# Sink attention in query halves of 64, with the probabilities scaled before the transpose

## What was changed

A block of 128 queries is computed as two halves of 64. The first half sees the 128 keys before its own block and the first 64 of its own, the second its own block and the last 64 of the one before, each with the 4 sinks: 196 columns for every block, in place of 260 (256 and 128 for the first two). A step's scores are eight matmuls of 64 by 64 weights in place of two of 64 by 128. The first 128 columns are transposed as one tile, the 64 others and the sinks as a second one, so that no side transposes are left. Values are multiplied for a group in 14 matmuls (12 where the group holds the first block) of 64 or 128 columns, with a second array of values, laid out by halves with the sinks, loaded by DMA. The probabilities are multiplied with the inverse denominators before the transpose, three tiles of a group by GpSimd and one by VectorE, and the output is copied from PSUM by ScalarE. The lag of the transposes grows from 2 to 4 steps, that of the values' product from 4 to 6, and the ring of probabilities from 6 to 12. The values are loaded ahead of the next keys and queries, and VectorE puts the masks together from two bands.

```diff
-    T_LAG, D_LAG, S_LAG, V_LAG, X_LAG = 2, 2, 4, 4, 6
+    D_LAG, T_LAG, V_LAG, X_LAG = 2, 4, 6, 6
...
             def load_body(it):
                 for b in range(BATCH):
-                    if b == 0 or not isinstance(it, int) or it < HEAD_PAIRS - 1:
-                        load_pair(it + b, 1 - b)
...
+                    sp.dma_start(half_values[b][:, :, :],
+                                 v_halves[b, bass.ds(it, 1), :, :].rearrange("a p n -> (a p) n")
+                                 .rearrange("p (n d) -> p n d", n=2 * NB)).then_inc(v_loaded[b], 16)
+                    if b == 0 or not isinstance(it, int) or it < HEAD_PAIRS - 1:
+                        load_pair(it + b, 1 - b)
...
-                pool.tensor_copy(inverse[:, group_slot(k), :, :].rearrange("p k (h d) -> p (k h) d", h=2),
-                                 denominator[:, group_slot(k), :, :].rearrange("p k h -> p (k h)").unsqueeze(2)
-                                 .to_broadcast([P, 4, DH])).then_inc(widened, 1)
+            def scale(it, k):
+                pool.wait_ge(inverted, groups(it, k) + 1)
+                pool.sem_inc(scale_begun, 1)
+                for j, heads in ((0, 2), (1, 1)):
+                    tile = probs[:, ring(k + j), 0:heads, :]
+                    pool.tensor_tensor(tile, tile, denominator[:, group_slot(k), j, 0:heads].unsqueeze(2).to_broadcast([P, heads, WIDTH]),
+                                       ALU.mult).then_inc(scaled, 1)
...
+            def outs_to_x(it, k):
+                act.wait_ge(out_ready, groups(it, k) + 1)
+                flat = x_all[:, :, :].rearrange("p j t -> p (j t)")
+                at = (it + k // BODY) * TOKENS + PAIR(k) * SEQ + BLOCK(k) * P
+                act.activation(flat[:, at:at + 2 * P], outs_at(k), ACT.Copy).then_inc(x_copied, 1)
...
-            def normalise(it, k):
-                dve.wait_ge(out_ready, groups(it, k) + 1)
...
+            def scale_last(it, k):
+                dve.wait_ge(inverted, groups(it, k) + 1)
+                dve.tensor_scalar(probs_at(k + 1, 1), probs_at(k + 1, 1), denominator[:, group_slot(k), 1, 1:2], None, op0=ALU.mult
+                                  ).then_inc(last_scaled, 1)
...
                 for h in range(2):
-                    pe.matmul(scores_at(k, h, 0, WIDTH[i]), queries(b, h, i), keys(b, h, i), start=True, stop=True
+                    before = own_keys(b, h, max(i - 1, 0))
+                    pe.matmul(half_scores_at(k, h, 0, 0, P), queries(b, h, i, 0), before, start=True, stop=True)
+                    pe.matmul(half_scores_at(k, h, 1, 0, P), queries(b, h, i, 1), own_keys(b, h, i), start=True, stop=True)
+                for h in range(2):
+                    low = raw[b][h * DH:(h + 1) * DH, KEY_AT[i] - SINKS:KEY_AT[i] + HALF]
+                    pe.matmul(half_scores_at(k, h, 0, P, WIDTH), queries(b, h, i, 0), low, start=True, stop=True)
+                    pe.matmul(half_scores_at(k, h, 1, P, WIDTH), queries(b, h, i, 1), tail_keys(b, h, i), start=True, stop=True
                               ).then_inc(scores_ready, 1)
...
+                pe.wait_ge(scaled, 2 * g + k % 2 + 1)
+                if k % 2:
+                    pe.wait_ge(last_scaled, g + 1)
                 for h in range(2):
...
+                    at = transposed_at(k)[:, 2 * h * P:2 * (h + 1) * P]
+                    pe.transpose(at[:, 0:P], probs_at(k, h)[:, 0:P], identity[:, :])
+                    last = pe.transpose(at[0:TAIL, P:2 * P], probs_at(k, h)[:, P:WIDTH], identity[:, :])
                 last.then_inc(transposed, 1)
...
+                if i:
                     for h in range(2):
+                        pe.matmul(out_at(k, h, 0, 1), values[b][:, i - 1, heads[h]], whole_T(k, h, 0), start=True, stop=False)
+                tail(0, 2 * i, start=i == 0)
+                for h in range(2):
+                    pe.matmul(out_at(k, h, 1, 3), values[b][:, i, heads[h]], whole_T_of_both(k, h), start=True, stop=False)
+                tail(1, max(2 * i - 1, 1), stop=False)
+                tail(2, 2 * i + 2)
+                for h in range(2):
+                    pe.matmul(out_at(k, h, 3, 4), values[b][:, i + 1, heads[h]], whole_T(k + 1, h, 1), start=True, stop=False)
+                last = tail(3, 2 * i + 1)
+                last.then_inc(out_ready, 1)
```

More of the change, by code:

```diff
@@ L84, in score_runs, with half_plan, local_sink_attention_and_two_ffns @@
     return runs
-def paired_plan(n_blocks, sinks):
-    segs, starts, columns, at = [], [], [], {}
+def half_plan(n_blocks, sinks):
+    width = P + P // 2 + sinks
+    columns, key_at = list(range(sinks)), []
     for block in range(n_blocks):
[L91 to L113, removed]
+        key_at.append(len(columns))
+        columns += list(range(block * P, (block + 1) * P))
+        columns += list(range(sinks))
+    return width, key_at, columns
+def local_sink_attention_and_two_ffns(nc, qk, v, v_halves, w1, w2, out, n_sink, window):
     BATCH, HEAD_PAIRS, _, QK = qk.shape
@@ L133, in local_sink_attention_and_two_ffns @@
     SINKS = attention_plan(NB, n_sink, window)[0][-1][-1][1]
-    SEG, KEY_START, KEY_COLUMNS = paired_plan(NB, SINKS)
+    WIDTH, KEY_AT, KEY_COLUMNS = half_plan(NB, SINKS)
+    HALF = P // 2
+    TAIL = HALF + SINKS
     KC = len(KEY_COLUMNS)
     assert QK == KC + SEQ
[L137 to L146, removed]
+    PROBS_RING = 12
+    MASKS = min(NB, 3)
     BODY = BATCH * NB
     ALL_STEPS = HEAD_PAIRS * BODY
-    FIRST_KEYS = [(0 if i == 0 else KEY_START[2 * i - 1] + WIDTH[2 * i - 1], KEY_START[2 * i + 1] + WIDTH[2 * i + 1])
-                  for i in range(3)]
-    T_LAG, D_LAG, S_LAG, V_LAG, X_LAG = 2, 2, 4, 4, 6
+    FIRST_KEYS = [(0 if i == 0 else KEY_AT[2 * i], KEY_AT[2 * i + 2] if i < 2 else KC) for i in range(3)]
+    D_LAG, T_LAG, V_LAG, X_LAG = 2, 4, 6, 6
     assert BODY % PROBS_RING == 0 and BODY % 4 == 0 and NB % 2 == 0
@@ L207, in local_sink_attention_and_two_ffns @@
         values = [attn(f"values{b}", [P, NB, P], F32) for b in range(2)]
-        sink_values = [attn(f"sink_values{b}", [P, 2, P], F32) for b in range(2)]
+        half_values = [attn(f"half_values{b}", [TAIL, 2 * NB, P], F32) for b in range(2)]
         zeros = attn("zeros", [P, BANK], F32R)
-        masks = attn("masks", [P, len(MASK_AT), WMAX], F32)
+        masks = attn("masks", [P, MASKS, WIDTH], F32)
+        bands = attn("bands", [P, 2, P], F32)
         identity = place("identity", [P, P], F32, at_identity)
-        probs = attn("probs", [P, PROBS_RING, WMAX, 2], F32)
-        probs_T = attn("probs_T", [P, 4, 2, 2 * P], F32)
-        sides = attn("sides", [P, 2, 3 * P], F32)
+        probs = attn("probs", [P, PROBS_RING, 2, WIDTH], F32)
+        probs_T = attn("probs_T", [P, 4 * 4 * P + 2 * P], F32)
         neg_max = attn("neg_max", [P, PROBS_RING, 2], F32)
@@ L232, in transposed_at, with own_keys @@
[L232 to L246, removed]
+        def own_keys(b, h, i):
+            return raw[b][h * DH:(h + 1) * DH, KEY_AT[i]:KEY_AT[i] + P]
@@ new lines, in tail_keys, with queries, scores_at, half_scores_at @@
+        def tail_keys(b, h, i):
+            end = KEY_AT[max(i - 1, 0)] + P + SINKS
+            return raw[b][h * DH:(h + 1) * DH, end - TAIL:end]
+        def queries(b, h, i, half):
+            at = KC + i * P + half * HALF
+            return raw[b][h * DH:(h + 1) * DH, at:at + HALF]
+        psum = ctx.enter_context(nc.psum_tensor("psum", [P, 8, BANK], F32))
+        def scores_at(k, h):
+            return psum[:, 2 * h + k % 2, 0:WIDTH]
+        def half_scores_at(k, h, half, lo, hi):
+            return psum[half * HALF:(half + 1) * HALF, 2 * h + k % 2, lo:hi]
@@ new lines, in probs_at, with transposed_at, probs_T_at, whole_T @@
+        def probs_at(k, h):
+            return probs[:, ring(k), h, :]
+        def transposed_at(k):
+            return psum[:, 4 + k % 2, :]
+        def probs_T_at(k):
+            return probs_T[:, k % 4 * 4 * P:(k % 4 + 1) * 4 * P]
+        def whole_T(k, h, half):
+            at = (k % 4 * 4 + 2 * h) * P + half * HALF
+            return probs_T[:, at:at + HALF]
+        def whole_T_of_both(k, h):
+            at, apart = (k % 4 * 4 + 2 * h) * P + HALF, 4 * P - HALF
+            return probs_T[:, at:at + 2 * apart].rearrange("p (k c) -> p k c", k=2)[:, :, 0:HALF]
@@ L248, in local_sink_attention_and_two_ffns, with tail_T, out_at, outs_at @@
+        def tail_T(k, h, half):
+            at = (k % 4 * 4 + 2 * h + 1) * P + half * HALF
+            return probs_T[0:TAIL, at:at + HALF]
+        def out_at(k, h, lo, hi):
+            return psum[h * DH:(h + 1) * DH, 6 + group_slot(k), lo * HALF:hi * HALF]
+        def outs_at(k):
+            return psum[:, 6 + group_slot(k), 0:2 * P]
         keys_loaded = [sem(f"keys_loaded{i}") for i in range(3)]
@@ L273, in local_sink_attention_and_two_ffns @@
         inverted = sem("inverted")
-        widened = sem("widened")
-        widen_begun = sem("widen_begun")
+        scaled = sem("scaled")
```

(135 more changed lines are left out.)

139 lines of the change are left out of this document (47 added, 92 removed).

## The program it belongs to

```python
is_sink = pos[None, :] < 4
rel = pos[:, None] - pos[None, :]
scores = np.where(is_sink | ((rel >= 0) & (rel < 128)), q @ k.T / 8, -1e9)
a = np.exp(scores - max(scores))
a = a / (sum(a) + 1e-9)
x = (a @ v), heads side by side                 # 1536 x 512
h = x @ w_in;  g = h * clip(h + 3, 0, 6) / 6;  x = g @ w_out
h = x @ w_in2; out = (h * sigmoid(1.702 * h)) @ w_out2
```

## Where the time went without the edit

| | us |
|---|---|
| median of 3 runs (lowest, highest) | 605.57 (604.99, 605.83) |
| the profiled execution's own time | 605.78 |
| its span | 604.0 |
| TensorE busy | 596.1 (99%) |
| VectorE, ScalarE, GpSimd busy | 410.5, 273.4, 168.8 |
| granted TensorE clock | 0.999 |

### Its profile

One profiled execution on the slowest core, in us unless ns is written; L12 is line 12 of the kernel. 1 busy time (PEld: TensorE's weight loads), 2 busy tenths in 40 slices (PEclk: granted clock), 3 DMA queues, 4 the chain that ended last, 5 costly groups with the idle time before them and its releaser, 6 DMA issues.

```text
span 604.0 us, 11151 instructions
## 1 busy us (share of the span) xinstructions
PE 596.1 (99%) x4089; PEld 529.1 (88%) x4089; DVE 410.5 (68%) x813; ACT 273.4 (45%) x587; POOL 168.8 (28%) x180
## 2 busy tenths in 40 slices
PE   8999999999999999999999999999999999999997
PEld 6878779898898989999898989999898999989896
DVE  5778996779896464765556987899755457644543
ACT  6778774456454232532324745456423234322322
POOL 3245441879910000000000797894000000000000
PEclk9999999999999999999999999999999999999999
DMA  7633281587876354453634568778637445455501
GB/s 237 229 124 141 95 334 36 193 296 252 309 311 229 138 193 173 151 215 132 231 123 157 191 222 287 259 282 309 229 139 261 174 157 211 135 212 209 214 29 70
DMA packets 16568, 119.09 MB, mean 197 GB/s; under 512 B 1936, under 2 KB 2832, under 8 KB 10384
## 3 DMA queue, kind: packets, MB, share of 16 engines
q1 hardware_dynamic: 16096, 118.20, 54.2%
q10 hardware_dynamic: 432, 0.39, 0.2%
HBM read 86.08 MB, written 32.51 MB: 196 GB/s over the span
## 4 chain that ended last, share of the span: by engine, by line
PE 89%; DVE 5%; issue 3%; ACT 2%; POOL 1%; DVEq 0%; ACTq 0%
PE psum L1030 12%; PE psum L1032 12%; PE psum L1031 12%; PE psum L1073 7%; PE psum L1072 7%; PE psum L1074 7%; PE psum L1067 6%; PE psum L1068 6%; PE psum L1069 6%; PE psum L960 4%; PE psum L1000 3%; PE psum L971 3%; DVE gated L902 1%; PE psum L1005 1%; POOL up_split L542 1%
## 5 line engine op out<-in xcount | busy, mean ns | idle before, releaser
L1030 PE MATMUL psum<-x_split,up_split 128*128 128x256 f32 x672 | 190.9, 284 | 0.5 <-POOL up_split L542 0.4
L1032 PE MATMUL psum<-x_split,up_split 128*128 128x256 f32 x672 | 190.1, 283 | 0.0
L1031 PE MATMUL psum<-x_split,up_split 128*128 128x256 f32 x672 | 190.1, 283 | 0.0
L1030 PEld LDWEIGHTS psum<-x_split,up_split 128*128 128x128 f32 x672 | 128.8, 192 | 4.9 <-POOL up_split L542 2.8
L1031 PEld LDWEIGHTS psum<-x_split,up_split 128*128 128x128 f32 x672 | 128.8, 192 | 1.6
L1032 PEld LDWEIGHTS psum<-x_split,up_split 128*128 128x128 f32 x672 | 128.8, 192 | 0.0
L542 POOL TENSOR_TENSOR up_split<-up_raw,up_split 128x512 fp32r<-128x512 f32 (+1 forms) x32 | 38.6, 1225 | 190.3 <-ACT up_split L633 190.3
L884 DVE TENSOR_TENSOR hidden<-psum,hidden 128x512 f32<-128x512 f32 x48 | 33.0, 687 | 77.5 <-PE psum L1032 77.5
L695 ACT ACTIVATE gated<-hidden,one_half 128x512 f32<-128x512 f32 x48 | 32.5, 719 | 100.2 <-DVE hidden L895 100.2
L1067 PE MATMUL psum<-gated_split,down_split 128*128 128x512 f32 x192 | 75.0, 391 | 0.0
L1068 PE MATMUL psum<-gated_split,down_split 128*128 128x512 f32 x192 | 75.0, 391 | 0.0
(11 more groups left out here) (80 smaller groups left out, 902.9 us busy)
## 6 DMA issues: line engine op xcount, KB each, us to landing
up_split<-kept_up SPq DMA_DIRECT2D x32, 1792.0 KB, 7.4
kept_up<-up_split SPq DMA_DIRECT2D x16, 1792.0 KB, 6.6
up_raw<-w SPq DMA_DIRECT2D x16, 512.0 KB, 8.6
down_raw<-w SPq DMA_DIRECT2D x16, 512.0 KB, 9.4
raw<-qk SPq DMA_DIRECT2D x7, 900.0 KB, 4.6
values<-v_keys SPq DMA_DIRECT2D x8, 384.0 KB
out<-y_stage SPq DMA_DIRECT2D x12, 256.0 KB, 8.6
raw<-qk SPq DMA_DIRECT2D x2, 194.0 KB, 4.1
```

The costliest lines, as they stand in the source:

```text
L1030: pe.matmul(product_at(q), w_high, x_high, start=d == 0, stop=False)
L1031: pe.matmul(product_at(q), w_high, x_low, start=False, stop=False)
L1032: last = pe.matmul(product_at(q), w_low, x_high, start=False, stop=d == 1)
```

## Expected

The prediction took TensorE to bound the attention (29.33 of 30 us busy): groups fall from 3.56 to about 3.25 us, 0.3 us on 24 groups or 7 us, less perhaps 1 us, giving 599 us, range 590 to 606.

## Measured

Slower: a run takes 3.1% more time than it did.

The change made the kernel slower: 624.77 us median (621.74 to 626.66, 4 runs) for 605.70 us, a ratio of 1.031 with a 95% interval of 1.0266 to 1.0354.

A forecast was written before the change was run, and what follows sets the result against it.

The forecast's parts named there:

- the prediction's sum: Attention, TensorE: 3.4 us for 3.9 in a full group, so about 3.25 us a group; other engines checked beside it.
- 1 us given back in a longer start and a deeper drain: Start and end of the attention: perhaps 1 us lost again from the 7 us gained over 24 groups.
- The way named for the slower side: Attention, TensorE: short matmuls cost a fixed 0.06 us a record, a group 4.5 us, kernel near 620 us; slower 0.19.
- scores of 64 by 64 weights: TensorE, scores of a group: 0.75 of the columns but 32 short records for 8, 1.2 us for 1.08.
- the values: TensorE, values' product of a full group: two thirds of the columns in 28 records, 1.25 us for 1.6.
- the transposes: TensorE, transposes of a group: those proper stay at 0.96 us, while three side transposes, 0.36 us, go.
- the 3.25 us taken for a group: Attention: the time at which TensorE could run a group after the change, for 3.56 us before.
- The prediction's gain: Attention: 0.3 us a group on 24 groups, 7 us, before perhaps 1 us given back.
- nearly a bound on GpSimd but covered: GpSimd: scaling plus weights' preparation, some 3 us a group from the seventh on; two groups of lag cover its latency.
- GpSimd's own part: GpSimd, scaling of 588 columns a group: about 1.6 us, from 0.733 us for 256 columns.
- "gets easier": VectorE: loses a 0.42 us product, half a side copy and some mask columns, gains one scaling, so its load falls.

## Review

### Why the prediction was wrong

The prediction was 599 us with a range of 590 to 606, faster with a chance of 0.74. The kernel took 624.8 us.

The main cause is one load. The second array of values has 68 rows (64 keys and 4 sinks), and that load runs on a quarter of the DMA engines: where only its packets are in flight there are four at a time, at a share of 0.25 and 83 GB/s, and about sixteen when the array has 64 rows or 80. What is queued behind it waits too: loads of keys and queries landed after 11.7 us in the median, and after 6.8 with the array cut in two. TensorE stood 16.3 us for keys and queries, with its clock granted at 0.50 for some microseconds behind such waits. Loading the same bytes as 64 and 4 rows took the changed kernel from 624.8 to 607.3 us. Padding to 80 rows, with 18% more bytes, took it to 609.1. Putting a 68-row load alone into the old kernel, its data unused but waited for, cost it 10.3 us (616.4 for 606.1), and with 64 rows 0.3 us. The Trainium skill has the rule, on the page DMA: Bandwidth & Descriptors, section Why a DMA increments its semaphore by 16 and not by 1: a load runs on the largest number of engines up to 16 that divides its slowest dimension. By that rule 68 makes 4 and both 64 and 80 make 16; the traces agree, with 4 packets in flight and with 16.

The step that failed is that the prediction's sum had no term for loads at all. It went through TensorE, VectorE, ScalarE and GpSimd, and passed over the new array of 408 KB, loaded eight times, and over the moved load order, both plain in the diff. Its "1 us given back in a longer start and a deeper drain" stands where 26 us had to be found. Of these the 68-row load is worth 17.5 us; the keys put ahead of the values again and the last weights loaded earlier gave another 4.9 us on top (607.3 to 602.4).

The load order, the obvious suspect once the waits for keys are seen, was not the main cause: with keys first the kernel still took 618.5 us, and with values first the old kernel kept its time (605.8 for 606.0). It mostly chose which load TensorE waited for. A smaller part was GpSimd's 6.5 us wait at the end for weights that SyncE had queued behind the last values; with them issued earlier the kernel took 611.0 in place of 618.5 us, and 602.4 in place of 606.1 when the 68 rows were cut.

The way named for the slower side was that short matmuls cost a fixed 0.06 us a record, so that a group takes 4.5 us and the kernel 620. It gave nearly the right time by luck: an undisturbed group takes 2.93 us. Its own figures do not give 620 either, for 24 groups of 4.5 in place of 3.56 us add 23 us, which makes 628. Of the terms for TensorE, scores of 64 by 64 weights take 0.84 us where 1.2 was taken, the values 1.07 where 1.25 was, the transposes 1.02 where 0.96 was; the 3.25 us taken for a group were too cautious.

The prediction's gain, 0.3 us a group or 7 us in all, lies near what the kernel shows once its loads are mended (with keys first, the array in 64 and 4 rows and the last weights loaded earlier it took 602.4 us, for 606.1 of the old kernel), but by two errors that partly cancel. By 24 groups of 2.93 us the gain would be 15 us, and the scaling, which the prediction held to be nearly a bound on GpSimd but covered, takes a good part back: with the multiplications left out the mended kernel takes 595.2 us, so they cost 7.2 us. GpSimd's own part was smaller than taken (1.38 us a group, for 1.6). What was wrong is that VectorE "gets easier": in the mended kernel it was full from 50 to 70 us, for 26.56 of 30 us before. GpSimd and VectorE scale at the same time, and VectorE's tile of 196 columns, which takes 0.68 us where a mask over as many columns takes 0.35, ends each time 0.12 us after the GpSimd instruction that it began behind. VectorE's sums and splits of 256 columns take 0.41 us beside an idle GpSimd and 0.82 to 1.36 us when they begin inside a GpSimd instruction, most often one of the weights' preparation. The Trainium skill says on the page SBUF — State Buffer, section Who interferes with whom, that VectorE's instructions with two inputs in SBUF contend with GpSimd's that read SBUF, for a shared port pair that is locked and not divided. The trace agrees for the sums and splits: all six that began behind a GpSimd instruction ended 0.28 us after it, while masks and copies, which read PSUM, took the same with and without GpSimd. The scaling tile has only one array as input, so this sentence doesn't cover it; the trace shows it held up all the same. That it is the port stays inferred.

VectorE's tile of each group moved to GpSimd changed nothing in the mended kernel (601.9 us): GpSimd was full from 50 to 60 us and VectorE from 60 to 70, whose sums and splits rose from 15.1 to 18.3 us. Moved to ScalarE it gave 600.4 us, 5.5 under the old kernel.

What stays open is how the 7.2 us divide between VectorE's scaling tile (16.0 us of its time over 24 groups) and its sums and splits (15.1 us, for 10.7 without scaling), and what the 3.0 us of idle time of the mended kernel near 17 us wait for: with 1 MB of later weights loaded later the time stayed within 1 us.

### What to carry to other kernels

When a diff adds or reshapes a load, read its row count before anything else, and look at the share and rate of the DMA engines while it lands. A share of 0.25 that lasts over several windows says that a quarter of them works; in a single window it can also mean that all of them worked for a quarter of the time. Cut such a load into a round part and a rest, or pad it. When several waits for different loads trade places as the order is changed, look for something that slows them all. And where an instruction's mean is above its usual time, look at single ones: here they took 0.41 us or up to 1.36, by what another engine had begun before.

### What the runs showed of the hardware that was not expected

- A load of 68 rows of 6 KB kept four packets in flight, a share of 0.25 and 83 GB/s; with 64 and with 80 rows about sixteen were in flight.
- Loads of 128 rows issued behind it were late: their last packets went four at a time as well.
- Matmuls with 64 by 64 weights and 128 or 68 columns went through at 32 records in about 0.84 us, 0.026 us each, and 64-column ones for the values at four records in 0.12 us; the 128-column ones before took 0.068 us a record.
- VectorE's sums and splits of 256 columns in SBUF took 0.41 us beside an idle GpSimd; begun behind a GpSimd instruction they ended 0.28 us after it, and the scaling tile of 196 columns 0.12 us after it. Masks and copies out of PSUM took no longer.
- Behind idle times of 8.9, 5.5, 3.7 and 2.5 us the granted clock fell to 0.50 for a while, and transposes then followed each other in 0.21 us in place of 0.11.
